# A three-stage fp32 kernel: where the parts of y, the last 'down' products, wout's low parts and the turns stand between its second and third stage and at its end

### What does this kernel compute?

```python
def _attn_ref(q, k, v, tau):            # 4 x 8 heads, 576 tokens, 64 wide
    scores = q @ k.T / sqrt(64)
    scores = where(scores >= max(scores) - tau, scores, -1e9)
    return softmax(scores) @ v

def _moe_ref(x, w_a, w_b, w_out):       # x 2304 x 512, d_ff 1536
    return ((x @ w_a) * (x @ w_b)) @ w_out

def _moe2_ref(x, w_in, w_out, g_ln):    # d_ff 1024
    h = x @ w_in
    solu = h * softmax(h)
    ln = (solu - mean(solu)) / sqrt(var(solu) + 1e-6) * g_ln
    return ln @ w_out
```

### What does the change do?

The parts of y for pair 0, n_hi, n_lo, the output tile and the raw wout have other places in SBUF, and the last two g of the last chunk have a place of their own (`g_last`, over the staging buffer). w_in is loaded four slices earlier, w_out already in the last chunk; ScalarE scales it there. The parts of y for pair 0 are made from slice 9 of the last chunk on. TensorE does `hidden(0)` right behind the last `up`, and the last three `down` behind it. GpSimd subtracts for wout's low parts, between its other work. In the tail, turns stand between halves of projects, and VectorE makes the low part of the last pair's first tile behind the second tile's statistics.

```diff
@@ -78,7 +79,10 @@
         xT = sb(outer, "xT", [P, NK, TOK])
-        stage = sb(outer, "stage", [P, 3, FK])
+        with ExitStack() as same:
+            stage = sb(same, "stage", [P, 3, FK])
+        g_last = sb(outer, "g_last", [P, 2, 2, CH], F32R)
         ident = sb(outer, "ident", [P, P])
         tau_in = sb(outer, "tau_in", [P, 1])
         neg_tau = sb(outer, "neg_tau", [P, 1])
@@ -153,6 +157,12 @@
         A11, A12, A22, S2, S3, S1, S4 = range(7)
         with ExitStack() as a:
+            n_hi = sb(a, "n_hi", [P, 2, NK2, P], F32R)
+            n_lo = sb(a, "n_lo", [P, 2, NK2, P], F32R)
+            o_sb = sb(a, "o_sb", [P, 2, DM])
+            wout_raw = sb(a, "wout_raw", [P, NK2, DM])
             ya_hi = sb(a, "ya_hi", [P, 7, 2, P], F32R)
             ya_lo = sb(a, "ya_lo", [P, 7, 2, P], F32R)
             h_negmax = sb(a, "h_negmax", [P, 2])
@@ -161,17 +171,12 @@
             mean_var = sb(a, "mean_var", [P, 2])
             small = sb(a, "small", [P, 8])
             halfpow = sb(a, "halfpow", [P, 1])
-            sb(a, "pad", [P, (2 * NK + 1) * CH + ROOM - 2 * 7 * 2 * P - 56])
-            o_sb = sb(a, "o_sb", [P, 2, DM])
-            sb(a, "pad2", [P, 4 * CH - 2 * DM])
+            sb(a, "pad", [P, 4 * 2 * DM - 2 * 7 * 2 * P - 56])
+            expo_0 = sb(a, "expo_0", [P, F2])
             expo_1 = sb(a, "expo_1", [P, F2])
-            expo_0 = sb(a, "expo_0", [P, F2])
             solu = sb(a, "solu", [P, F2])
             normed = sb(a, "normed", [P, F2])
-            n_hi = sb(a, "n_hi", [P, 2, NK2, P], F32R)
-            n_lo = sb(a, "n_lo", [P, 2, NK2, P], F32R)
-            wout_lo_sb = sb(a, "wout_lo_sb", [P, NK2, DM], F32R)
             win_sums = sb(a, "win_sums", [P, 3, 2, 2, BANK], F32R)
             y_sums = sb(a, "y_sums", [P, 4, 2, P])
...
@@ -515,9 +526,10 @@
                 sp.wait_ge(x_normed, NK * c)
                 load_inverse(c, inverse_x)
-            sp.wait_ge(ab_done, (NCH - 1) * NF + W_IN_FREE)
+            sp.wait_ge(ab_done, LAST + 2)
             sp.dma_start(win_raw[:, :, :], w_in.rearrange("(k p) n -> p k n", p=P)).then_inc(win_in, 16)
-            sp.wait_ge(win_lo, 7)
+            sp.wait_ge(y_done, LAST + 4)
             sp.dma_start(wout_raw[:, :, :], w_out.rearrange("(k p) n -> p k n", p=P)).then_inc(wout_in, 16)
             def store(i, j):
@@ -637,22 +649,32 @@
                 pool.wait_ge(var_done, n + 1)
                 pool.tensor_tensor(small[:, 3:4], small[:, 2:3], halfpow[:, :], ALU.pow).then_inc(rstd_done, 1)
-            pool.wait_ge(ab_done, NF * (NCH - 1) + 10)
+            def low_wout(ks):
+                for k in ks:
+                    pool.wait_ge(wout_hi, k + 1)
+                    pool.tensor_tensor(wout_lo_sb[:, k, :], wout_raw[:, k, :], wout_hi_sb[:, k, :].bitcast(F32),
+                                       ALU.subtract).then_inc(wout_lo, 1)
+            pool.wait_ge(ab_done, LAST + 10)
             pool.wait_ge(y_out_act, (NK // 2) * 2)
             pool.wait_ge(y_out_dve, (NK // 2) * 2)
             sum_y(0)
-            pool.wait_ge(g_lo_done, NF * NCH)
-            pool.wait_ge(ab_done, NF * NCH)
+            pool.wait_ge(y_done, LAST + 8)
+            pool.memset(halfpow[:, :], -0.5).then_inc(half_set, 1)
             low_y(0)
-            pool.memset(halfpow[:, :], -0.5).then_inc(half_set, 1)
+            sum_y(1)
+            pool.wait_ge(win_lo, 7)
+            low_wout(range(5))
+            low_y(1, (0, 1))
             pool.wait_ge(half_set, 1)
-            sum_y(1)
-            low_y(1, (0, 1))
             rstd(0, 0)
             low_y(1, (2, 3))
+            low_wout(range(5, 7))
             rstd(0, 1)
+            low_wout(range(7, NK2))
             pool.wait_ge(y_out_act, (NK // 2) * (NCH + 1))
             pool.wait_ge(y_out_dve, (NK // 2) * (NCH - 1))
             sum_y(2)
@@ -797,8 +819,9 @@
                 at_least(act, g_lo_done, NF * c + f)
                 act.activation(gate[:, :], PS[:, 2 * (f % 2), 0:CH], ACT.Copy).then_inc(a_copied, 1)
                 act.wait_ge(g_done, NF * c + f + 1)
-                at_least(act, y_done, NF * c + f - 1)
-                act.activation(g_hi[:, f % 2, :], gate[:, :], ACT.Copy).then_inc(g_hi_done, 1)
+                if not (c is LAST_CHUNK and f >= NF - 2):
+                    at_least(act, y_done, NF * c + f - 1)
+                act.activation(g_part(g_hi, 0, c, f), gate[:, :], ACT.Copy).then_inc(g_hi_done, 1)
             high_w(0, (2,))
             high_w(1, (0, 1))
@@ -819,19 +842,20 @@
                 y_out(c - 1)
                 for f in range(NF):
                     high_gate(c, f)
-            high_x(NCH - 1)
-            y_out(NCH - 2)
-            for f in range(NF):
-                high_gate(NCH - 1, f)
-                for b in {6: (B11, B21), 7: (B22,), 8: (T3,), 9: (T2,), 10: (T1, T4)}.get(f, ()):
-                    if b < T3:
-                        act.wait_ge(win_in, 16)
-                    else:
-                        act.wait_ge(win_sum_done, b - T3 + 1)
-                    if b > T3:
-                        act.wait_ge(ab_done, NF * (NCH - 1) + 7 + b - T2)
-                    act.activation(win(b)[:, 0], raw(b), ACT.Copy).then_inc(win_hi, 1)
+            def high_win(b):
+                if b < T3:
+                    act.wait_ge(win_in, 16)
+                else:
+                    act.wait_ge(win_sum_done, b - T3 + 1)
+                if b > T3:
+                    act.wait_ge(ab_done, LAST + 7 + b - T2)
+                act.activation(win(b)[:, 0], raw(b), ACT.Copy).then_inc(win_hi, 1)
+            def scale_wout(ks):
+                for k in ks:
+                    act.wait_ge(wout_in, 16)
+                    act.activation(wout_raw[:, k, :], wout_raw[:, k, :], ACT.Copy, scale=gain[:, k:k + 1]).then_inc(wout_scaled, 1)
             def high_y(p, parts=range(3)):
                 for part in parts:
@@ -847,10 +871,11 @@
                         act.activation(ya_hi[:, A22], y_block(p, 1, slice(1, 2)), ACT.Copy).then_inc(ya_hi_done, 1)
             def high_wout():
-                act.wait_ge(wout_in, 16)
                 act.wait_ge(ab_done, NF * NCH)
                 for k in range(NK2):
-                    act.activation(wout_hi_sb[:, k, :], wout_raw[:, k, :], ACT.Copy, scale=gain[:, k:k + 1]).then_inc(wout_hi, 1)
+                    act.wait_ge(wout_scaled, k + 1)
+                    act.activation(wout_hi_sb[:, k, :], wout_raw[:, k, :], ACT.Copy).then_inc(wout_hi, 1)
             def copy_first(p):
@@ -890,19 +915,33 @@
                 if not final:
                     high_normed(p, 0)
-            act.wait_ge(ab_done, NF * NCH)
-            act.wait_ge(y_out_dve, (NK // 2) * (NCH - 1))
-            high_y(0)
+            high_x(NCH - 1)
+            y_out(NCH - 2)
+            for f in range(NF):
+                high_gate(LAST_CHUNK, f)
+                for b in {6: (B11, B21), 7: (B22,), 8: (T3,), 9: (T2,), 11: (T4,)}.get(f, ()):
+                    high_win(b)
+                scale_wout({7: range(3), 8: range(3, 6), 9: range(6, NK2)}.get(f, ()))
+                if f == 9:
+                    act.wait_ge(y_done, LAST + 8)
+                    act.wait_ge(y_out_dve, (NK // 2) * 2)
+                    high_y(0, (0,))
+                if f == 10:
+                    high_y(0, (1, 2))
+                    high_win(T1)
             copy_first(0)
+            high_wout()
+            act.wait_ge(y_done, LAST + 9)
             expo_step(0, 0)
             high_y(1, (0,))
+            act.wait_ge(y_done, LAST + 10)
             expo_step(0, 1)
             high_y(1, (1, 2))
             y_out(NCH - 1, range(NK))
             copy_first(1)
+            act.wait_ge(g_lo_done, NF * NCH)
             high_normed(0, 0)
-            high_wout()
             high_normed(0, 1)
             expo_step(1, 0)
             expo_step(1, 1)
...
@@ -1108,13 +1147,6 @@
                 if f == 11:
                     low_win(T4)
-            def low_wout(ks):
-                for k in ks:
-                    dve.wait_ge(wout_hi, k + 1)
-                    dve.scalar_tensor_tensor(out=wout_lo_sb[:, k, :], in0=wout_raw[:, k, :], scalar=gain[:, k:k + 1],
-                                             in1=wout_hi_sb[:, k, :].bitcast(F32), op0=ALU.mult,
-                                             op1=ALU.subtract).then_inc(wout_lo, 1)
@@ -1197,10 +1229,15 @@
                 dve.tensor_tensor(flat(n_lo[:, j, :, :]), TURNED, flat(n_hi[:, j, :, :]).bitcast(F32),
                                   ALU.subtract).then_inc(n_lo_done, 1)
-            def tiles(p):
+            def tiles(p, final=False):
                 hidden_sums(p)
+                if isinstance(p, int) and p == 0:
+                    dve.wait_ge(y_done, LAST + 11)
                 solu_step(p, 0)
                 norm_step(p, 0)
+                if isinstance(p, int) and p == 0:
+                    dve.wait_ge(y_done, LAST + 12)
                 normed_step(p, 0)
```

(89 more changed lines are left out.)

### What did one profiled run look like?

The page is one execution under the profiler, slowest core; times in us unless marked ns, Lnnn a source line. Parts: engine busy times, 40 slices in busy tenths (PEclk is TensorE's granted clock), DMA queues, the critical chain, the costliest instruction groups (busy, mean ns, idle before and its releaser), DMA issues.

```text
span 1000.7 us, 16650 instructions
## 1 busy us (share of the span) xinstructions
PE 968.9 (97%) x5790; PEld 920.5 (92%) x5790; DVE 572.5 (57%) x912; ACT 431.4 (43%) x761; POOL 327.2 (33%) x314
## 2 busy tenths in 40 slices
PE   5999999999999999999999999999998989999997
PEld 4999999999998999999999999999998768888876
DVE  6788788878778644222222222222235697888883
ACT  3777777777778543212112112112123433333331
POOL 2777777777778100000000000000002434433320
PEclk9999999999999999999999999999999889999999
DMA  6666666666762543110010010000020200000001
GB/s 177 159 160 163 157 157 157 158 162 161 168 136 56 168 127 95 32 33 1 0 31 0 0 31 0 0 0 0 1 84 7 78 22 22 21 21 21 21 22 42
DMA packets 51572, 71.40 MB, mean 71 GB/s; under 512 B 14552, under 2 KB 24920, under 8 KB 51536
## 3 DMA queue, kind: packets, MB, share of 16 engines
q1 hardware_dynamic: 51536, 70.94, 27.4%
HBM read 33.25 MB, written 5.32 MB: 39 GB/s over the span
## 4 chain that ended last, share of the span: by engine, by line
PE 90%; DVE 5%; issue 1%; DMA 1%; ACT 1%; SPq 1%; POOL 0%; DVEq 0%
PE PS L1291 12%; PE PS L1308 10%; PE PS L1309 10%; PE PS L1310 10%; PE PS L1253 9%; PE PS L1255 8%; PE PS L1375 5%; PE PS L1376 5%; PE PS L1377 5%; PE PS L1397 3%; PE PS L1399 3%; PE PS L1398 3%; PE PS L1449 3%; PE PS L1447 3%; PE PS L1448 3%; PE PS L1435 2%
## 5 line engine op out<-in xcount | busy, mean ns | idle before, releaser
L564 POOL TENSOR_TENSOR p_lo<-prob,p_hi 128x576 fp32r<-128x576 f32 x144 | 207.9, 1445 | 50.3 <-ACT p_hi L694 48.4
L1253 PE MATMUL PS<-ops 128*128 128x288 f32 x642 | 182.0, 305 | 15.0 <-DVE ops L1017 6.6
L1308 PE MATMUL PS<-x_hi,w_ab_rolled 128*128 128x384 f32 x576 | 192.5, 334 | 0.2 <-DVE w_ab_rolled L973 0.2
L1309 PE MATMUL PS<-x_lo,w_ab_rolled 128*128 128x384 f32 x576 | 192.4, 334 | 0.0
L1310 PE MATMUL PS<-x_hi,w_ab_rolled 128*128 128x384 f32 x576 | 192.4, 334 | 0.0
L1056 DVE TENSOR_TENSOR gate<-gate,PS 128x384 f32<-128x384 f32 x72 | 39.9, 554 | 245.6 <-ACT gate L798 245.6
L1255 PE MATMUL PS<-ops 128*128 128x288 f32 x642 | 177.2, 297 | 0.0
L798 ACT ACTIVATE gate<-PS 128x384 f32<-128x384 f32 x72 | 35.4, 492 | 264.8 <-PE PS L1310 264.8
L609 POOL TENSOR_TENSOR y_sums<-xT 128x256 f32<-128x256 f32 x9 | 6.6, 737 | 429.6 <-PE PS L1310 429.5
L1253 PEld LDWEIGHTS PS<-ops 128*128 128x128 f32 x642 | 122.2, 190 | 24.3 <-issue 12.2
L941 DVE TENSOR_REDUCE neg_max<-PS 128x1 f32<-128x576 f32 x144 | 108.4, 755 | 59.9 <-PE PS L1255 59.7
(11 more groups left out here) (114 smaller groups left out, 1661.5 us busy)
## 6 DMA issues: line engine op xcount, KB each, us to landing
qk_raw<-qkT_dram SPq DMA_DIRECT2D x32, 288.0 KB, 3.0
ops<-qk_hi SPq DMA_DIRECT2D x62, 144.0 KB
ops<-qk_hi SPq DMA_DIRECT2D x31, 288.0 KB
ops<-qk_lo SPq DMA_DIRECT2D x62, 144.0 KB
v_raw<-v_tiles_dram SPq DMA_DIRECT2D x32, 160.0 KB, 2.7
xT<-head_sb SPq DMA_DIRECT2D x32, 144.0 KB, 3.2
out_dram<-o_sb SPq DMA_DIRECT2D x18, 256.0 KB, 2.0
stage<-inverse_dram SPq DMA_DIRECT2D x20, 192.0 KB, 3.7
```

What stands on the lines that cost most here:

```text
L564: pool.tensor_tensor(p_lo[:, s, :], prob[:, s, :], p_hi[:, r, :].bitcast(F32), ALU.subtract).then_inc(p_lo_done, 1)
L1253: pe.matmul(ps[:, b, 0:HALF], weights[0][:, r, own], moving[0][:, r, cols], start=(n == 0), stop=False)
L1308: pe.matmul(bank, w[:, 0, :], x_hi[:, k, :], start=(k == 0), stop=False)
L1309: pe.matmul(bank, w[:, 0, :], x_lo[:, k, :], start=False, stop=False)
```

### What were the times without the change?

| | |
|---|---|
| time, median of 3 runs | 1003.35 us (1000.21 to 1003.78) |
| the profiled execution's own time | 1002.53 us |
| its span | 1000.7 us |
| mean granted TensorE clock | 0.991 of full speed |
| PE busy | 968.9 us (97%) |
| DVE, ACT, POOL busy | 572.5, 431.4, 327.2 us |
| the chain that ended last | PE 90%, DVE 5% |

### Faster or slower?

The edit saved 1.5% of the run time.

The changed kernel takes 987.19 us (median, 986.5 to 987.56) against 1003.0 us: a ratio of 0.9846, 95% interval 0.9826 to 0.9867, 15.8 us less. The profiled execution took 986.5 us with a span of 984.7 us, 16.0 us shorter than the span before. It is the fastest of the four executions; its mean granted clock is 1.000, that of the other three 0.998. The interval goes by all executions of both kernels, so it does not centre on the ratio of the two medians.

A forecast was written before the change was run, and what follows sets the result against it. TensorE was taken as the limit in the steady part, losing time in waits at two seams; 4.5 + 2.5 + 1 + 5.5 + 4 = 17.5 us, less 1 us for sharing, gave 987 us, range 981 to 995.

The forecast's parts named there:

- First seam: Passage into the second product: hidden(0) starts at once, three 'down' follow with ready inputs; 4.5 of 3.57 + 2 us back.
- The wait in front of the first turn and its slow stretch: VectorE reaches the first normed tile 5 us earlier; of the 1.65 us wait and its slow clock, 2.5 us back.
- wout's low parts off VectorE: Eight low parts (5.38 us) leave the chain to turn(1,0); its 3.85 us wait shrinks to about 1 us, slow stretch goes: 5.5 us.
- small waits: Added to the gain around turn(1,0): 1 us more from small waits of TensorE.
- Tail: At the kernel's end, half a project (2.7 us) fills most of the 3.46 us wait and the clock stays up: 4 us.
- Sharing between GpSimd and VectorE: 1 us taken off the summed gains for sharing between the two engines.
- The rival: GpSimd needs over 3 us per low part, delays pair 1's y parts and reciprocal roots; about 1006 us; slower given 0.02.

### Why was the prediction right?

The main cause of the 15.8 us is that TensorE no longer waits long for other engines at the seam into the last layer and in the tail. Its four waits there shrink from 12.5 to 3.8 us in sum, and the half clock that followed them goes: TensorE's busy time falls from 968.9 to 962.2 us with the same matmuls. So nearly 9 us are idle time and some 6 us are clock. That the second part is the clock was shown apart: with throw-away matmuls in the four waits, placed by two more semaphore waits, and no other work changed, the kernel before took 996.85 in place of 1003.19 us.

The prediction named these waits, the half clock behind each, and what would take each away; its terms summed to 16.5 us. Step by step (turn(p,j) is the transpose of tile j of pair p; the first seam is the passage from the gated layer to the third stage):

- **First seam, forecast 4.5 us, measured 3.7.** The argument was that hidden(0) starts at once because the parts of y for the first pair are made under the last 'up' products. With the parts made late again, and one 'down' back in front of hidden(0), the kernel took 991.16 us; with only that 'down' back it took 987.21, as the changed kernel. So the early parts gained and the new order of 'down' did not. Up to turn(0,0), counted from the last 'up', the kernel before takes 25.8 us; with everything but the early parts and that 'down' 24.8, with the early parts too 20.4, and with the new order 21.1. The first of these steps is the place of its own for the last g (read from the traces, not tested apart), the second, 4.4 us, the early parts. What the forecast missed is a new wait of 1.27 us inside hidden(0), for VectorE's sums.
- **The wait in front of the first turn and its slow stretch, forecast 2.5, measured 2.4** (1.02 + 1.40). The size was right, the reason only in part. VectorE does reach the first normed tile 5 us earlier, as was said, but TensorE is earlier too: with one 'down' back in front of hidden(0), the wait is 1.55 us, nearly the 1.65 us of before. It is down to 0.71 us in the changed kernel because TensorE, which there waits 1.27 us inside hidden(0), comes later to it. And the stretch of 1.40 us does not follow such a wait each time, so that part was in some measure luck.
- **wout's low parts off VectorE, forecast 5.5 and 1 for small waits, measured 6.4** (3.89 + 2.48). Put back on VectorE alone, they cost 4.90 us there, the wait in front of turn(1,0) was 3.69 us again, and the kernel took 991.92 us. That ScalarE also made the high parts earlier did not bring this gain. On GpSimd each low part took 1.27 us, at the cheap end of the 1.3 to 2.2 us assumed; the 2.16 us behind the upper figure were measured beside a subtraction of VectorE.
- **Tail, forecast 4, measured 3.7.** With only the order of the tail put back the wait of 3.46 us returned and the kernel took 991.83 us. Half a project, 2.7 us, covers most of that wait, 0.74 us is left.
- **Sharing between GpSimd and VectorE, forecast -1.** In the trace after, it is seen at the new wait of 1.27 us (below), inside the first term. It comes from the early parts of y, not from wout's low parts: with wout's low parts back on VectorE the wait is still 1.32 us. A further 0.6 us is lost between turn(1,1) and turn(2,0), and that is not sharing: the kernel before with its waits filled, where GpSimd has none of wout's work, takes 16.43 us there as well (16.45 in the changed kernel, 15.85 before). In both, TensorE comes through turn(1,1) at the full clock and then waits 0.23 to 0.24 us for VectorE's sums. So the 1 us taken off was about right in size and only partly for the reason given.

The rival, that GpSimd would need over 3 us for each low part and hold back what queues behind, did not happen (no working was given for its 1006 us): between 792.6 and 794.3 us GpSimd even stood waiting for VectorE before the second reciprocal root.

The early parts of y (with one 'down'), wout's low parts and the order of the tail, each taken back, cost 4.0, 4.7 and 4.6 us by the medians, 13.3 of 15.8 us. The changed kernel was not run again beside them; by the ratios to the kernel before, each from its own rounds, the costs are 2.3, 3.7 and 2.9 us, with intervals that overlap that of the changed kernel. The traces bear out the medians: from the last 'up' to the last matmul the three take 3.7, 4.5 and 4.9 us more than the 212.89 us of the changed kernel.

That leaves 2.6 of the 15.6 us by which this part got shorter. 1.4 us are the slow stretch between turn(0,0) and turn(0,1), which none of the three had, and 1.1 us the wait in front of hidden(0), which came back as 2.49 and not 3.57 us: ScalarE's high part of the last g waited 1.65 us for TensorE's 'down' before the change, and no longer does since that g has a place of its own.

The wait of 1.27 us can be read off the changed kernel's timelines, first GpSimd's, then VectorE's, then ScalarE's; last, two such subtractions of VectorE before the change, with GpSimd idle:

```profile
767.06 2.41 POOL L637 TENSOR_TENSOR ya_lo<-y_sums,ya_hi 128x768 fp32r<-128x768 f32 x1 [2.23 <-ACT ya_hi L869]
769.42 1.72 POOL L640 TENSOR_TENSOR ya_lo<-y_sums,ya_hi 128x256 fp32r<-128x256 f32 x1
```

```profile
766.54 1.22 DVE L1123 TENSOR_TENSOR win_sums<-win_raw,win_sums 128x1024 fp32r<-128x1024 f32 x1
768.27 2.27 DVE L1123 TENSOR_TENSOR win_sums<-win_raw,win_sums 128x1024 fp32r<-128x1024 f32 x1 [0.52 <-ACT win_sums L853]
770.47 0.54 DVE L1095 TENSOR_TENSOR gate<-gate,PS 128x384 f32<-128x384 f32 x1
```

```profile
771.04 0.53 ACT L824 ACTIVATE g_last<-gate 128x384 fp32r<-128x384 f32 x1 [2.00 <-DVE gate L1095]
```

```profile
766.97 2.35 DVE L1084 TENSOR_TENSOR win_sums<-win_raw,win_sums 128x1024 fp32r<-128x1024 f32 x2
```

Two subtractions of one shape, each with both inputs in SBUF, take 1.22 and 2.27 us on VectorE, where the two took 2.35 us together before. The second has GpSimd's subtractions beside it from start to end. The first has one beside it for its last 0.7 us and is no longer for it; there it is GpSimd's that stretches, to 2.41 us from 1.84 before the change, and the next, of 128x256, takes 1.72 us in place of 0.73. The last gate starts a microsecond late, ScalarE waits 2.00 us for it, and everything behind, down to the sums that hidden(0) needs, is late by as much. The Trainium skill says in "GPSIMD Engine Reference", section "Key points", that GpSimd shares its SBUF interfaces with VectorE and that VectorE instructions with two SBUF inputs contend. By that rule, the trace agrees: 2.27 against 1.22 us. No kernel was run with this overlap removed.

### What carries over to other kernels?

Price a wait of TensorE as its length and the slow stretch behind it: here 12.5 us of waits carried some 6 us of half clock with them. Where a wait can't be removed, independent work put into it (half a project, or even matmuls whose result is thrown away, 0.56% here) saves that second part. Look for the engine whose chain ends in the wait, and move work off that chain to one that idles there, even if it is twice as slow per element; the order of TensorE's own products matters less than when their inputs are ready. Their order can still decide where a wait falls: one of 1.55 us cost a slow stretch in some executions, and 1.27 and 0.71 us in its place did not in the trace.

### What did the runs show of the hardware?

- The granted clock of TensorE fell from full (2.4 GHz) towards half (1.2 GHz) after short waits too, and not always after a wait of the same length. Behind 1.55 us in front of turn(0,0), in the kernel with one 'down' put back, the window of 4 us from 792 us had 0.57, and two of that kernel's four executions, with a mean clock of 1.000 in place of 0.996, took 2.5 us less; behind 1.59 us at the same place, with the parts of y late as well, the window from 796 us had 1.00. Behind waits of 0.71 to 1.32 us it never fell in these traces. The length of the slow stretch differs also: a project behind a wait of 3.46 us took 6.39 us in one kernel and 7.50 us in another. The Trainium skill, "TensorE: Matmul & The Clock Gate", section "What's actually happening", puts it as "the default state is throttled, and activity releases the throttle"; the filled waits agree, with 1.00 in place of 0.59 to 0.61.
- The subtraction of two SBUF operands of 128x512 cost GpSimd 1.27 us and VectorE 0.61 us (4.90 for eight); a 128x1024 one cost VectorE 1.2 us (2.35 for two) with GpSimd idle and 2.27 us beside subtractions of GpSimd, which slowed as well (128x256: 1.72 in place of 0.73 us).
